# Queries times the key-value matrix: one plain float32 matmul in place of three float32r passes on split operands

### What is the reference?

```python
q_s = softmax(q, axis=-1)          # exp(q - max) / (sum + 1e-9)
k_s = softmax(k, axis=2)           # over the sequence
kv  = einsum('bhsd,bhse->bhde', k_s, v)
att = einsum('bhsd,bhde->bhse', q_s, kv)
x = att.transpose(0, 2, 1, 3).reshape(4608, 512)
x = (silu(x @ w_gate) * (x @ w_val)) @ w_out                 # d_ff 1536
out = max(max(x @ w1, x @ w2), x @ w3) @ w_out2              # d_ff 768
```

### What was edited?

The key-value matrix gets one float32 tile for each pair, `kv[P, PAIRS, P]`, and the transposed queries one float32 tile `qT`. The roundings to hi and the subtractions to lo of both are gone from ScalarE, VectorE and GpSimd. A bank that held a QT item is free after ScalarE's copy. X is one matmul of float32 operands. Four semaphores fall away or change their names, and batch 0's lists lose the entries of the work that is gone.

```diff
 # VectorE's list of batch 0: the six ("QT", n) are removed
 # GpSimd's list of batch 0: the four ("split_kv", n) are removed
-        kv = sb("kv", [P, P])
-        kv_hi = sb("kv_hi", [P, PAIRS, P], F32R)
-        kv_lo = sb("kv_lo", [P, PAIRS, P], F32R)
+        kv = sb("kv", [P, PAIRS, P])
...
-        qT_hi = sb("qT_hi", [P, PAIRS, HALF], F32R)
-        qT_lo = sb("qT_lo", [P, PAIRS, HALF], F32R)
+        qT = sb("qT", [P, PAIRS, HALF])
...
-            def split_kv(b, p):
-                pool.wait_ge(kv_hi_ready, PAIRS * b + p + 1)
-                pool.tensor_tensor(kv_lo[:, p, :], kv[:, :], kv_hi[:, p, :].bitcast(F32), ALU.subtract)\
-                    .then_inc(kv_lo_ready, 1)
...
                 elif kind == "KV":
-                    number = PAIRS * b + m
-                    act.wait_ge(k_rec_ready, number + 1)
+                    act.wait_ge(k_rec_ready, PAIRS * b + m + 1)
                     if b == 0 and m == 0:
                         act.wait_ge(filled, FILLS)
-                    else:
-                        act.wait_ge(kv_lo_ready, number)
-                    act.activation(kv[0:HD, 0:HD], src[0:HD, 0:HD], ACT.Copy, scale=k_rec[0:HD, m:m + 1])\
-                       .then_inc(kv_scaled, 1)
-                    act.activation(kv[HD:P, HD:P], src[HD:P, HD:P], ACT.Copy, scale=k_rec[HD:P, m:m + 1])\
-                       .then_inc(item_out_act, 1)
-                    act.wait_ge(kv_scaled, number + 1)
-                    act.wait_ge(item_out_act, number + 1)
-                    act.activation(kv_hi[:, m, :], kv[:, :], ACT.Copy).then_inc(kv_hi_ready, 1)
+                    act.activation(kv[0:HD, m, 0:HD], src[0:HD, 0:HD], ACT.Copy, scale=k_rec[0:HD, m:m + 1])\
+                       .then_inc(kv_upper, 1)
+                    act.activation(kv[HD:P, m, HD:P], src[HD:P, HD:P], ACT.Copy, scale=k_rec[HD:P, m:m + 1])\
+                       .then_inc(kv_lower, 1)
                 elif kind == "QT":
                     c = m % QRING * QT
                     act.wait_ge(item_done, NITEMS * b + n + 1)
-                    act.activation(qT_hi[:, :, c:c + QT],
+                    act.activation(qT[:, :, c:c + QT],
                                    src[:, 0:PAIRS * QT].rearrange("p (n t) -> p n t", t=QT),
-                                   ACT.Copy).then_inc(qT_hi_ready, 1)
+                                   ACT.Copy).then_inc(qT_ready, 1)
...
-                elif kind == "QT":
-                    c = m % QRING * QT
-                    dve.wait_ge(qT_hi_ready, QTILES * b + m + 1)
-                    dve.tensor_tensor(qT_lo[:, :, c:c + QT],
-                                      src[:, 0:PAIRS * QT].rearrange("p (n t) -> p n t", t=QT),
-                                      qT_hi[:, :, c:c + QT].bitcast(F32), ALU.subtract)\
-                       .then_inc(item_out_dve, 1)
...
                     half, p = divmod(m, PAIRS)
-                    last_q = item_no(b, "QT", QRING * half + QRING - 1)
-                    pe.wait_ge(item_out_dve, dve_items(b, last_q + 1))
-                    pe.wait_ge(kv_lo_ready, PAIRS * b + p + 1)
-                    pe.matmul(dst[:, 0:HALF], kv_hi[:, p, :], qT_hi[:, p, :], start=True, stop=False)
-                    pe.matmul(dst[:, 0:HALF], kv_hi[:, p, :], qT_lo[:, p, :], start=False, stop=False)
-                    mm = pe.matmul(dst[:, 0:HALF], kv_lo[:, p, :], qT_hi[:, p, :], start=False, stop=True)
+                    pe.wait_ge(qT_ready, QTILES * b + QRING * half + QRING)
+                    pe.wait_ge(kv_upper, PAIRS * b + p + 1)
+                    pe.wait_ge(kv_lower, PAIRS * b + p + 1)
+                    mm = pe.matmul(dst[:, 0:HALF], kv[:, p, :], qT[:, p, :], start=True, stop=True)
```

More of the change, by code:

```diff
@@ L73 @@
     ("max_q", 0), ("max_k", 0), ("max_q", 1), ("KM", 0), ("sum_q", 0), ("max_k", 1), ("max_q", 2),
-    ("KM", 1), ("max_k", 2), ("KV", 0), ("sum_q", 1), ("KM", 2), ("QT", 0), ("max_k", 3), ("sum_q", 2),
-    ("KV", 1), ("KM", 3), ("max_q", 3), ("KV", 2), ("QT", 1), ("sum_q", 3), ("max_q", 4), ("QT", 2),
+    ("KM", 1), ("max_k", 2), ("KV", 0), ("sum_q", 1), ("KM", 2), ("max_k", 3), ("sum_q", 2),
+    ("KV", 1), ("KM", 3), ("max_q", 3), ("KV", 2), ("sum_q", 3), ("max_q", 4),
     ("KV", 3), ("max_q", 5), ("sum_q", 4), ("split_x", 0), ("split_x", 1), ("split_x", 2), ("split_x", 3),
-    ("sum_q", 5), ("QT", 3), ("QT", 4), ("QT", 5), ("split_x", 4), ("X", 4), ("split_x", 5), ("X", 5),
+    ("sum_q", 5), ("split_x", 4), ("X", 4), ("split_x", 5), ("X", 5),
     ("split_x", 6), ("X", 6), ("split_x", 7), ("X", 7),
@@ L81 @@
     ("subtract_q", 0), ("subtract_q", 1), ("scale_q", 0), ("subtract_q", 2), ("scale_q", 1),
-    ("split_kv", 0), ("scale_q", 2), ("split_kv", 1), ("subtract_q", 3), ("weight", 0), ("split_kv", 2),
-    ("scale_q", 3), ("subtract_q", 4), ("weight", 1), ("split_kv", 3), ("subtract_q", 5), ("scale_q", 4),
+    ("scale_q", 2), ("subtract_q", 3), ("weight", 0),
+    ("scale_q", 3), ("subtract_q", 4), ("weight", 1), ("subtract_q", 5), ("scale_q", 4),
     ("weight", 2), ("scale_q", 5), ("weight", 3), ("weight", 4), ("weight", 5),
@@ L300, in item_no, with x_items @@
     return ITEMS[b].index((kind, n))
-def dve_items(b, n):
+def x_items(b, n):
     count = 0
@@ L308, in dve_items @@
         for kind, m in ITEMS[of][:n] if of == b else ITEMS[of]:
-            count += kind == "QT" or (kind == "X" and (of > 0 or m >= PAIRS))
+            count += kind == "X" and (of > 0 or m >= PAIRS)
     return count
@@ L510, in program @@
             sem("q_eps_ready"), sem("q_rec_ready"), sem("q_ready"))
-        kv_scaled, kv_hi_ready, kv_lo_ready, qT_hi_ready = (
-            sem("kv_scaled"), sem("kv_hi_ready"), sem("kv_lo_ready"), sem("qT_hi_ready"))
+        kv_upper, kv_lower, qT_ready = sem("kv_upper"), sem("kv_lower"), sem("qT_ready")
         item_done = sem("item_done")
-        item_out_act, item_out_dve = sem("item_out_act"), sem("item_out_dve")
+        x_out_ready = sem("x_out_ready")
         x_stored = [sem(f"x_stored{n}") for n in range(2)]
@@ L590, in _ @@
                 pool.memset(v_tile(b, p)[:, :, P:], 1.0).then_inc(filled, 1)
-            pool.memset(kv[:, :], 0.0).then_inc(filled, 1)
+            pool.memset(kv[:, :, :], 0.0).then_inc(filled, 1)
             def split_unit(n):
@@ L723, in next_after @@
                         split_wout(GROUPS[n].step, (3, 7).index(i))
-            def third_after(e):
-                if e[0] == "item" and ITEMS[e[1]][e[2]][0] == "KV":
-                    split_kv(e[1], ITEMS[e[1]][e[2]][1])
             for step, n in POOL_0:
@@ L733, in _ @@
                     scale_q(0, n)
-                elif step == "split_kv":
-                    split_kv(0, n)
                 else:
@@ L744, in _ @@
                 next_after(earlier(n - 1))
-                third_after(earlier(n - 3))
             next_after(order[-1])
@@ L782, in store_x @@
             def store_x(b, half):
-                sp.wait_ge(item_out_dve, dve_items(b, item_no(b, "X", 4 * half + 3) + 1))
+                sp.wait_ge(x_out_ready, x_items(b, item_no(b, "X", 4 * half + 3) + 1))
                 skip = BLOCK - HALF if b == 0 else 0
@@ L1347, in item_out @@
                         dve.wait_ge(op_lo_pool, 3 * (pair + 1))
-                    dve.tensor_copy(x_out[half][:, p, skip:], src[:, skip:HALF]).then_inc(item_out_dve, 1)
+                    dve.tensor_copy(x_out[half][:, p, skip:], src[:, skip:HALF]).then_inc(x_out_ready, 1)
             def first_gate(j):
@@ L1506, in second_after @@
             def second_after(e):
-                if e[0] == "item" and ITEMS[e[1]][e[2]][0] == "QT":
-                    item_out(e[1], e[2])
-                elif e[0] == "product":
+                if e[0] == "product":
                     _, n, i = e
@@ L1567, in first_second @@
                 if j == 0:
-                    pe.wait_ge(item_out_dve, dve_items(0, NITEMS))
+                    pe.wait_ge(x_out_ready, x_items(0, NITEMS))
                 pe.wait_ge(first_h_lo, j + 1)
@@ L1589, in item @@
                     elif last == "KV":
-                        pe.wait_ge(item_out_act, PAIRS * of + number + 1)
+                        pe.wait_ge(kv_lower, PAIRS * of + number + 1)
+                    elif last == "QT":
+                        pe.wait_ge(qT_ready, QTILES * of + number + 1)
                     elif of == 0 and last == "X" and number < PAIRS:
@@ L1593, in item @@
                     else:
-                        pe.wait_ge(item_out_dve, dve_items(of, before + 1))
+                        pe.wait_ge(x_out_ready, x_items(of, before + 1))
                 if kind == "KM":
```

### What does the profiler show before the change?

How to read it: one execution, slowest core, us unless ns; L and a number is a source line. 1 busy time by engine, 2 the same in 40 slices (tenths; PEclk the granted TensorE clock), 3 DMA queues, 4 the chain that set the end, 5 groups by cost and what they waited for, 6 DMA issues and landing times.

```text
span 1512.2 us, 20750 instructions
## 1 busy us (share of the span) xinstructions
PE 1479.5 (98%) x7002; PEld 1229.6 (81%) x7002; DVE 810.3 (54%) x1340; ACT 542.8 (36%) x996; POOL 655.8 (43%) x525
## 2 busy tenths in 40 slices
PE   7799999999999999999999999999999999999999
PEld 7677778888788888888888888888888888888898
DVE  5656476855867647655464444534633533543444
ACT  5545354534434324432342222444322322322322
POOL 5667565657523335321251152878813313312211
PEclk9899999999999999999999999999999999999999
DMA  9997586876767665745656564395775485475595
GB/s 251 297 352 253 191 271 225 278 244 223 266 209 232 205 232 169 236 145 156 228 178 199 179 195 156 119 360 219 267 260 174 138 282 185 148 232 180 173 326 189
DMA packets 180375, 333.51 MB, mean 221 GB/s; under 512 B 13872, under 2 KB 68144, under 8 KB 172592
## 3 DMA queue, kind: packets, MB, share of 16 engines
q1 hardware_dynamic: 175088, 322.75, 64.8%
q10 hardware_dynamic: 5184, 9.44, 1.9%
HBM read 256.90 MB, written 75.24 MB: 220 GB/s over the span
## 4 chain that ended last, share of the span: by engine, by line
PE 88%; DVE 4%; ACT 3%; issue 3%; DMA 1%; POOL 1%; SPq 1%; ACTq 0%; DVEq 0%
PE round L1673 13%; PE round L1675 13%; PE round L1676 13%; PE y_bank L1701 9%; PE y_bank L1702 8%; PE y_bank L1703 8%; PE third_bank L1673 5%; PE third_bank L1675 5%; PE third_bank L1676 5%; PE att_bank L1606 2%; PE round L1559 1%; PE round L1561 1%; PE round L1560 1%; ACT xops L1215 1%; PE att_bank L1611 1%
## 5 line engine op out<-in xcount | busy, mean ns | idle before, releaser
L663 POOL TENSOR_TENSOR h<-hid,h 128x512 fp32r<-128x512 f32 (+1 forms) x156 | 201.1, 1290 | 515.4 <-ACT h L1172 515.2
L1673 PE MATMUL round<-xops,wring 128*128 128x512 f32 (+1 forms) x930 | 356.6, 383 | 3.3 <-DVE c L1397 2.8
L1676 PE MATMUL round<-xops,wring 128*128 128x512 f32 (+1 forms) x930 | 352.7, 379 | 0.0
L1675 PE MATMUL round<-xops,wring 128*128 128x512 f32 (+1 forms) x930 | 352.7, 379 | 0.0
L1462 DVE TENSOR_TENSOR y_sb<-y_sb,y_bank 128x512 f32<-128x512 f32 x232 | 158.5, 685 | 229.8 <-PE y_bank L1703 229.4
L1673 PEld LDWEIGHTS round<-xops,wring 128*128 128x128 f32 x930 | 174.8, 188 | 39.0 <-DVE c L1397 3.2
L1676 PEld LDWEIGHTS round<-xops,wring 128*128 128x128 f32 x930 | 174.8, 188 | 33.4
L1675 PEld LDWEIGHTS round<-xops,wring 128*128 128x128 f32 x930 | 175.0, 188 | 31.5
L1172 ACT ACTIVATE h<-hid 128x512 fp32r<-128x512 f32 (+1 forms) x156 | 95.4, 612 | 203.9 <-DVE hid L1423 125.6
L1701 PE MATMUL y_bank<-h,wout 128*128 128x512 f32 x384 | 151.7, 395 | 0.0
L1703 PE MATMUL y_bank<-h,wout 128*128 128x512 f32 x384 | 149.7, 390 | 0.0
(11 more groups left out here) (202 smaller groups left out, 2570.9 us busy)
## 6 DMA issues: line engine op xcount, KB each, us to landing
wring<-kept SPq DMA_DIRECT2D x216, 512.0 KB, 4.1
wout<-kept_o SPq DMA_DIRECT2D x36, 1024.0 KB, 6.8
wring<-kept SPq DMA_DIRECT2D x108, 256.0 KB, 3.3
stage<-x_dram SPq DMA_DIRECT2D x32, 512.0 KB, 5.9
kept<-wring SPq DMA_DIRECT2D x9, 1792.0 KB, 9.5
kept<-wring SPq DMA_DIRECT2D x12, 1024.0 KB, 6.2
raw<-w_g SPq DMA_DIRECT2D x21, 512.0 KB, 5.6
x_dram<-y_sb SPq DMA_DIRECT2D x36, 256.0 KB, 4.2
```

Of the source, the lines that this page charges most:

```text
L663: pool.tensor_tensor(h[:, t, 1, 0:cols], hid[:, t, 0:cols], h[:, t, 0, 0:cols].bitcast(F32), ALU.subtract).then_inc(h_lo_ready, 1)
L1673: pe.matmul(dst[:, 0:g.cols], hi, x1, start=(i in (1, 5) and c == 0), stop=False, skip_group_check=True)
L1675: pe.matmul(dst[:, 0:g.cols], hi, x2, start=False, stop=False, skip_group_check=True)
L1676: mm = pe.matmul(dst[:, 0:g.cols], lo, x1, start=False, stop=(c == 1), skip_group_check=True)
```

### How long did it take before?

| what | before |
|---|---|
| time, median of 3 runs (lowest to highest) | 1513.75 us (1512.98 to 1514.53) |
| span of the profiled execution | 1512.2 us |
| TensorE matmuls busy | 1479.5 us (98%) |
| VectorE busy | 810.3 us (54%) |
| ScalarE busy | 542.8 us (36%) |
| GpSimd busy | 655.8 us (43%) |
| start to start of float32r 128x512 matmuls in the main products | 0.23 us |
| one qT_lo subtraction on VectorE (128x384) | 0.55 us |
| first and last record of the X products | 25.6 and 718.8 us |

### Faster or slower?

The edit hardly moved the run time (+0.19%).

| what | kernel before | changed kernel |
|---|---|---|
| median | 1513.75 us (13 runs) | 1517.23 us (13 runs, 1514.06 to 1520.66) |
| ratio, with 95% interval | | 1.0019 (1.0010 to 1.0028) |
| span of the profiled execution | 1512.2 us | 1515.8 us |

The change costs 0.19%, 2.9 us by the ratio (the medians differ by 3.5 us): slower, inside the range that was forecast, where 7.25 us more were forecast. One of the 13 executions of the kernel before was a slow one of 4979.57 us, which the ratio leaves out.

The account below looks back on a forecast made before the run. The prediction took TensorE to bound the kernel where the change acts: 1513.75 us, plus 10.6 us for 56 dearer threaded items, less 3 us for removed work, gives about 1521 us, range 1514 to 1528 us.

Parts of the forecast that it names:

- The mechanism: Threaded items between main products: TensorE is busy all the time from 600 us, so each nanosecond added per item lengthens the span.
- the price of the plain float32 product: X on TensorE: two passes of 288 columns take 0.58 us (0.50 to 0.67), 0.19 us more; +10.6 us over 56 items.
- The term of what comes off: Removed VectorE, ScalarE and GpSimd work: mostly off the path, pays only in TensorE waits from 75 to 200 us; 3 us back.
- The rival that was named: Waits nearly all vanish, first batch ends 1 us earlier, item costs 0.50 us: about 1509 us; faster by over 0.2%: 0.10.

### Why was the prediction right in its direction and wrong in its size?

**The main cause of the measured outcome: each of the 64 products of queries and key-value matrix (an X) costs TensorE 0.09 us more, and most of what that adds is given back by the splits that are gone, the roundings to hi and subtractions to lo.** With X alone turned into a plain float32 matmul and all splits kept, the kernel took 1520.8 us, 5.9 us (0.40%) more than the kernel before. With the splits alone gone and three passes kept, it took 1509.7 us, 5.2 us (0.34%) less. Both together were measured at +0.19% (2.9 us) and again at +0.16% (2.4 us). The parts multiply to 1.0040 x 0.9966 = 1.0006; with intervals of about 0.13% each that doesn't contradict the whole, and 1.5 to 2 us of it has no cause that these runs single out. Nor do they show where all of the 5.9 us lies. From 196 us to the last X TensorE waits for 2.3 of 522 us, and the 39 X that lie there cost 3.7 us by two traces at full clock; the share of the 24 X before that isn't separated from the scatter of 1.3 us between executions.

**The mechanism was right.** TensorE sets the pace where the change acts: it is busy 120.00 of 120 us from 600 to 720 us, before and after, and two plain float32 passes over 288 columns are dearer than three float32r passes. Slower came true.

**The step that failed is the price of the plain float32 product.** The prediction took its price per column from the key-value products, 1.17 ns for a column and pass, and from the transposes, 0.86 ns, put two passes of 288 columns between 0.50 and 0.67 us, and settled on 0.58 us, 0.19 us more than before: +10.6 us over 56 items. Measured, net of the next product's own step, an X costs 0.48 to 0.49 us, 0.09 us more: 5.0 us over 56 items, 5.8 us over all 64. The price lies just under the lower bound. It is 0.48 / 576 = 0.83 ns per column and pass, at a granted clock of 1.00 (2.4 GHz) two steps of the clock. The 1.17 ns came from a row that adds up unlike passes. A key-value product takes 576 rows (tokens) in four matmuls of 128 and a fifth of 64, so that two of its ten passes have half the rows. The trace before, taken in narrow windows so that its rows come apart (start us, us, engine, line, operation, tiles, form, count), shows them:

```profile
664.09 0.27 PE L1606 MATMUL att_bank<-v_sb,k_sb 128*128 128x129 f32 x1
664.20 0.83 PE L1606 MATMUL att_bank<-v_sb,k_sb 128*128 128x129 f32 x6
664.87 0.28 PE L1606 MATMUL att_bank<-v_sb,k_sb 128*128 128x129 f32 x1
665.07 0.49 PE L1606 MATMUL att_bank<-v_sb,k_sb 64*128 64x129 f32 x2
665.49 0.50 PE L1673 MATMUL third_bank<-xops,wring 128*128 128x512 f32 x1
665.82 0.39 PE L1675 MATMUL third_bank<-xops,wring 128*128 128x512 f32 x1
```

The seven steps between passes of 128 rows take 0.78 us, 0.111 us each or 0.86 ns per column, as in the transposes. The step to the passes of 64 rows takes 0.20 us, those two 0.42 us, and the product behind them 0.33 us where 0.23 is usual. So some 0.4 of the 1.51 us are the price of the two half-height passes, which an X doesn't have. The prediction spread it over all ten and scaled it up with the columns. Why passes of 64 rows take so long, the runs don't show.

The Trainium skill (FP8 and Floating Point Precision, TensorE Precision Notes) says that true float32 takes four passes through the array. The trace agrees in time if not in records: it records two passes, and 0.48 us is four times 0.12 us where one float32r pass of the same shape takes 0.13 us from start to start. An estimate from the count on that page of the Trainium skill and the 0.13 us of the trace, four passes for three, would have been +0.13 us for an X, nearer to the measured 0.09 us than the 0.19 us of the prediction.

**The term of what comes off was too small, 3 us against 5.2 us, and looked at the wrong place.** The prediction said that the removed splits could pay where TensorE waits between 75 and 200 us, and that a quicker first batch would be held up by transfers. These waits hardly moved: of 4.4 us idle from 75 to 130 us and 6.0 us from 130 to 200 us, 3.8 and 5.6 us stayed, and with X alone changed and every split kept they were 3.4 and 5.6 us, so that even this little is no sign of the relieved VectorE. The first batch is where more than half of it was won: with the splits alone gone its first query product started at 23.3 us and not at 25.6 us, since it no longer waited for VectorE's lo part of the queries, and TensorE reached the key maxima of batch 1 at 39.7 us and not at 42.5 us.

**The rival that was named, about 1509 us, was half right.** It had X at 0.50 us, close to the truth, but counted on the waits from 75 to 200 us to vanish. With the splits gone and the three passes kept, so that X cost nothing more, the kernel came to that figure by another way: 1509.7 us.

### What carries over to other kernels?

Price a matmul from passes of the form that it will have, in rows too, and look first whether a row of the profile adds up unlike ones: two passes of half the rows in a group of ten raised its mean from 0.111 to 0.151 us. Read the price from its start to the second start behind it, since part of a plain float32 matmul shows in the matmul that follows. On an engine that is busy all the time, count what a change adds there for every item, and look for what it gives back where that engine is not yet busy, in the serial first stage.

### What did the runs show of the hardware?

Part of the price of two records can lie in the third. In the trace after, the float32r matmul behind the two float32 records of X starts 0.27 us after the first of them, and takes 0.44 us to its successor where 0.23 us is usual.

A plain float32 matmul over 64 rows took longer than one over 128. Its two passes of 129 columns took 0.42 us from start to start and the step to them 0.20 us, where passes over 128 rows step by 0.111 us.

How the clock ran behind a wait of 2.8 us differed between executions. The granted clock behind it was 0.77 of full over 15 us in one execution of the changed kernel and 1.00 in another, with the same wait ahead of it; 1.2 GHz stood there for some 7 us. With the wait filled by 24 records of small matmuls it was 1.00 in all three profiles taken, and the kernel before gained 1.4 us from that too (0.09%, with an interval from 0.01% to 0.18%).

The granted clock also fell between 12 and 24 us, to 0.72 to 0.86, in all five profiles in which X was a plain float32 matmul, and stayed at 1.00 in the three with float32r passes, although no X has run by then. TensorE had waited for its first transfers and key maxima just before. Whether the form of X has to do with it, or the chance of these transfers, stays open.
